# Earlier copies of the transform's sums, and a column stage in three fp32r products

**Profiler page.** The page is one execution under the profiler, slowest core; times in us unless marked ns, Lnnn a source line. Parts: engine busy times, 40 slices in busy tenths (PEclk is TensorE's granted clock), DMA queues, the critical chain, the costliest instruction groups (busy, mean ns, idle before and its releaser), DMA issues.

```text
span 1545.8 us, 21655 instructions
## 1 busy us (share of the span) xinstructions
PE 1412.2 (91%) x8728; PEld 1224.3 (79%) x8728; DVE 708.9 (46%) x1291; ACT 486.7 (31%) x887; POOL 320.3 (21%) x245
## 2 busy tenths in 40 slices
PE   5454679999999999999999999999999999999998
PEld 1233458999877788999887788999888988989998
DVE  0346325665343345765243345765234444444443
ACT  2213224433332324443333324443333222232222
POOL 1424104553220014542120014552120000000000
PEclk8677789999999999999999999999999999999999
DMA  8595344532322324441323324441321000000000
GB/s 260 145 279 160 99 120 134 148 109 61 109 79 89 113 70 137 134 118 48 94 73 92 111 74 132 134 119 47 93 60 45 29 28 28 1 28 28 21 15 21
DMA packets 93877, 142.42 MB, mean 92 GB/s; under 512 B 13113, under 2 KB 57097, under 8 KB 93649
## 3 DMA queue, kind: packets, MB, share of 16 engines
q1 hardware_dynamic: 93776, 141.03, 31.0%
HBM read 89.60 MB, written 51.38 MB: 91 GB/s over the span
## 4 chain that ended last, share of the span: by engine, by line
PE 88%; DMA 4%; ACT 2%; issue 2%; SPq 2%; DVE 2%; POOL 0%; ACTq 0%; DVEq 0%; POOLq 0%
PE all_bank L105 15%; PE all_bank L107 14%; PE all_bank L106 14%; PE all_bank L1010 12%; PE all_bank L1012 12%; PE all_bank L1011 12%; PE all_bank L987 3%; PE all_bank L944 2%; DVE pre_part_lo L753 1%; DMA pre_in<-a_scr 1%; SPq L310 1%; PE all_bank L924 1%; PE all_bank L923 1%; PE all_bank L1026 1%; DMA pre_v_raw<-in_moe_V 1%
## 5 line engine op out<-in xcount | busy, mean ns | idle before, releaser
L1010 PE MATMUL all_bank<-all_w_parts,all_hidden_hi 128*128 128x256 f32 x1568 | 450.6, 287 | 0.0
L622 ACT ACTIVATE all_hidden_hi<-all_bank 128x512 fp32r<-128x512 f32 (+1 forms) x400 | 235.6, 589 | 655.0 <-PE all_bank L107 654.9
L1012 PE MATMUL all_bank<-all_w_parts,all_hidden_hi 128*128 128x256 f32 x1568 | 439.9, 281 | 0.0
L1011 PE MATMUL all_bank<-all_w_parts,all_hidden_lo 128*128 128x256 f32 x1568 | 439.8, 280 | 0.0
L796 DVE SCALAR_TENSOR_TENSOR all_hidden_lo<-all_bank,all_hidden_hi 128x512 fp32r<-128x512 f32 (+1 forms) x400 | 271.6, 680 | 339.2 <-ACT all_hidden_hi L622 337.9
L105 PE MATMUL all_bank<-all_turned_lo,all_w_parts 128*128 128x512 f32 (+1 forms) x800 | 323.8, 405 | 2.6 <-DVE all_turned_lo L790 2.6
L107 PE MATMUL all_bank<-all_turned_hi,all_w_parts 128*128 128x512 f32 (+1 forms) x800 | 314.7, 393 | 0.0
L106 PE MATMUL all_bank<-all_turned_hi,all_w_parts 128*128 128x512 f32 (+1 forms) x800 | 313.5, 392 | 0.0
L1010 PEld LDWEIGHTS all_bank<-all_w_parts,all_hidden_hi 128*128 128x128 f32 x1568 | 295.8, 189 | 4.4 <-issue 4.4
L1011 PEld LDWEIGHTS all_bank<-all_w_parts,all_hidden_lo 128*128 128x128 f32 x1568 | 295.9, 189 | 3.9 <-issue 3.9
L1012 PEld LDWEIGHTS all_bank<-all_w_parts,all_hidden_hi 128*128 128x128 f32 x1568 | 295.5, 188 | 0.0
(11 more groups left out here) (100 smaller groups left out, 1303.0 us busy)
## 6 DMA issues: line engine op xcount, KB each, us to landing
all_tokens<-tokens_scr SPq DMA_DIRECT2D x24, 512.0 KB, 4.2
out_y<-all_tokens SPq DMA_DIRECT2D x24, 512.0 KB, 2.9
all_in<-in_x SPq DMA_DIRECT2D x42, 224.0 KB, 2.8
a_scr<-all_out SPq DMA_DIRECT2D x42, 224.0 KB, 2.2
all_in<-a_scr SPq DMA_DIRECT2D x42, 224.0 KB, 3.5
c_scr<-all_out SPq DMA_DIRECT2D x42, 224.0 KB, 2.4
all_in<-c_scr SPq DMA_DIRECT2D x42, 224.0 KB, 3.3
tokens_scr<-all_out SPq DMA_DIRECT2D x42, 224.0 KB, 2.2
```

Source lines behind the costliest of these rows:

```text
L622: act.activation(hidden_hi[:, m, 0:w], ring[e % 4][:, 0:w], ACT.Relu).then_inc(hi_done, 1)
L1010: pe.matmul(to, hidden_hi[:, m, token], lo, start=m == 0, stop=False)
L1011: pe.matmul(to, hidden_lo[:, m, token], hi, start=False, stop=False)
L1012: done = pe.matmul(to, hidden_hi[:, m, token], hi, start=False, stop=m == M - 1)
```

**Old kernel.**

| | us |
|---|---|
| median of 3 runs | 1549.59 (1547.2 to 1549.94) |
| profiled execution, its own time | 1547.59 |
| its span | 1545.8 |
| PE busy | 1412.2 (91%) |
| PE weight loads busy | 1224.3 (79%) |
| DVE busy | 708.9 (46%) |
| ACT busy | 486.7 (31%) |
| POOL busy | 320.3 (21%) |

**Task.**

```python
# attn: x (4, 3136, 256) fp32, filt_r/filt_i (1569, 256)
X = np.fft.rfft(x, axis=1)
y = np.fft.irfft(X * (filt_r + 1j * filt_i)[None], n=3136, axis=1)
# moe: U (3136, 32), V (32, 3136), w_ch1 (256, 1024), w_ch2 (1024, 256)
h = y.transpose(0, 2, 1) @ U @ V
u = y + h.transpose(0, 2, 1)
a = u + np.maximum(u @ w_ch1, 0.0) @ w_ch2
# moe2: g_ln (256), its own w_ch1, w_ch2
mu = np.mean(a, axis=-1, keepdims=True)
var = np.mean((a - mu) ** 2, axis=-1, keepdims=True)
xn = (a - mu) / np.sqrt(var + 1e-06) * g_ln
out = a + np.maximum(xn @ w_ch1, 0.0) @ w_ch2
```

**Patch.** ScalarE's copies of finished sums leave `transform` for a function `sums_out`, which is called at the head of each place, before that place's `round_hidden`. The column stage of batches 1 to 3 rounds its input on ScalarE and takes the rest on GpSimd, two places ahead, and multiplies in three fp32r products (`three`, as in the other stages) in place of one plain fp32 matmul; the matrix `w_1` is split once by VectorE. The parts use the two buffers `part_hi` and `part_lo` that the other two stages use. An input buffer of the column stage is free when it is split, and ScalarE and GpSimd start their transforms at place -2.

```diff
@@ -226,7 +226,7 @@
         v_all, v_tail = mem.sb("v_all", [128, PER_BATCH, NT, 128], F32R), mem.sb("v_tail", [128, 2, 128], F32R)
         t_all = mem.sb("t_all", [128, B * D], F32R)
         ident, copies = mem.sb("ident", [128, 128]), mem.sb("copies", [2 * RANK, 128])
-        w_1, w_4_hi, w_4_lo = mem.sb("w_1", [P, P]), mem.sb("w_4_hi", [P, P], F32R), mem.sb("w_4_lo", [P, P], F32R)
+        w_1_hi, w_1_lo, w_4_hi, w_4_lo = (mem.sb(n, [P, P], F32R) for n in ("w_1_hi", "w_1_lo", "w_4_hi", "w_4_lo"))
         g_both = mem.sb("g_both", [P, H, 2, RANK], F32R)
         gains = mem.sb("gains", [128, KB])
         bank = mem.banks()
@@ -242,7 +242,8 @@
             v_raw, v_tail_in = pre.sb("v_raw", [128, FULL]), pre.sb("v_tail_in", [128, 2, 128])
             a_f, a_w = pre.slots("f", [Q, 2, 2, D], n=A_FILTERS), pre.slots("w", [Q, 2, W], n=A_W)
             a_cross = pre.slots("cross", [Q, 2 * D], n=A_CROSS)
-            u_raw, w_turned, w_4 = pre.sb("u_raw", [P, H * RANK]), pre.sb("w_turned", [P, P]), pre.sb("w_4", [P, P])
+            u_raw = pre.sb("u_raw", [P, H * RANK])
+            w_turned, w_1, w_4 = (pre.sb(n, [P, P]) for n in ("w_turned", "w_1", "w_4"))
 
 
         direct = mem.slots("direct", [Q, 2 * D])
@@ -266,6 +267,7 @@
         raw_loaded, gains_loaded = mem.sems("raw_loaded", 4), mem.sem("gains_loaded")
         v_rounded, v_split, matrix_scaled, matrix_rounded, matrix_split = (mem.sem(n) for n in (
             "v_rounded", "v_split", "matrix_scaled", "matrix_rounded", "matrix_split"))
+        w_1_rounded, w_1_split = mem.sem("w_1_rounded"), mem.sem("w_1_split")
         w_4_rounded, w_4_split, g_summed, g_rounded, g_split = (mem.sem(n) for n in (
             "w_4_rounded", "w_4_split", "g_summed", "g_rounded", "g_split"))
         pads_cleared, cross_cleared = mem.sem("pads_cleared"), mem.sem("cross_cleared")
@@ -277,6 +279,7 @@
 
         columns_summed, columns_copied = mem.sem("columns_summed"), mem.sem("columns_copied")
         w_rounded, w_split, a_rounded, a_split = (mem.sem(n) for n in ("w_rounded", "w_split", "a_rounded", "a_split"))
+        columns_rounded, columns_split = mem.sem("columns_rounded"), mem.sem("columns_split")
         x_summed, multiplied, y_ready = mem.sem("x_summed"), mem.sem("multiplied"), mem.sem("y_ready")
         y_rounded, y_split, c_summed, c_copied = (mem.sem(n) for n in ("y_rounded", "y_split", "c_summed", "c_copied"))
         c_rounded, c_split = mem.sem("c_rounded"), mem.sem("c_split")
@@ -440,7 +443,7 @@
                 if n < IN:
                     return
                 if stage == 0:
-                    sp.wait_ge(columns_summed, item(b, i) + 1)
+                    sp.wait_ge(columns_split, item(b - 1, i) + 1)
                 elif stage == 1:
                     sp.wait_ge(a_split, item(b - 1, i) + 1)
                 else:
@@ -556,11 +559,10 @@
                 act.wait_ge(t_replicated, b + 1)
                 act.activation(half(t_all, b), s_bank[:, 0:D], ACT.Copy).then_inc(t_rounded, 1)
 
-            def transform(g):
+            def sums_out(g):
+
                 if g - 1 in DONE:
                     copy_t(DONE[g - 1])
-                if g - 3 in DONE:
-                    round_t(DONE[g - 3])
                 if g - 1 in COLUMNS:
                     b, i = COLUMNS[g - 1]
                     n = use(0, b, i)
@@ -573,6 +575,16 @@
                     act.wait_ge(out_stored[n % OUT], 16 * (n // OUT))
                     act.wait_ge(c_summed, item(b, i) + 1)
                     act.activation(b_out[n % OUT][:], t_bank[:P, :], ACT.Copy).then_inc(c_copied, 1)
+                if g - 1 in ROWS:
+                    b, i = ROWS[g - 1]
+                    n = use(2, b, i)
+                    act.wait_ge(out_stored[n % OUT], 16 * (n // OUT))
+                    act.wait_ge(rows_summed, item(b, i) + 1)
+                    act.activation(b_out[n % OUT][:], s_bank[:P, :], ACT.Copy).then_inc(rows_copied, 1)
+
+            def transform(g):
+                if g - 3 in DONE:
+                    round_t(DONE[g - 3])
                 if g - 2 in FREQUENCIES:
                     b, i = FREQUENCIES[g - 2]
                     k = item(b - 1, i)
@@ -580,6 +592,15 @@
                     if k >= 2:
                         act.wait_ge(c_summed, item(b, i) - 1)
                     act.activation(y_hi[k % 2][:], direct[k % 2][:], ACT.Copy).then_inc(y_rounded, 1)
+                if g + 2 in COLUMNS:
+                    b, i = COLUMNS[g + 2]
+                    n = use(0, b, i)
+                    act.wait_ge(in_loaded[n % IN], 16 * (n // IN + 1))
+                    if i >= PARTS:
+                        act.wait_ge(columns_summed, item(b, i) - PARTS + 1)
+                    elif b > 1:
+                        act.wait_ge(t_added, item(b, i) - PARTS + 1)
+                    act.activation(part_hi[i % PARTS][:], b_in[n % IN][:], ACT.Copy).then_inc(columns_rounded, 1)
                 if g + 2 in FREQUENCIES:
                     b, i = FREQUENCIES[g + 2]
                     n, k = use(1, b, i), item(b - 1, i)
@@ -590,8 +611,8 @@
                     act.wait_ge(in_loaded[n % IN], 16 * (n // IN + 1))
                     if i >= PARTS:
                         act.wait_ge(x_summed, item(b, i) - PARTS + 1)
-                    elif b > 1:
-                        act.wait_ge(t_added, item(b, i) - PARTS + 1)
+                    else:
+                        act.wait_ge(columns_summed, PAIRS * (b + 1) - PARTS + i + 1)
                     act.activation(part_hi[i % PARTS][:], b_in[n % IN][:], ACT.Copy).then_inc(a_rounded, 1)
                 if g + 2 in ROWS:
                     b, i = ROWS[g + 2]
@@ -602,13 +623,6 @@
                     else:
                         act.wait_ge(x_summed, PAIRS * (b + 1) - PARTS + i + 1)
                     act.activation(part_hi[i % PARTS][:], b_in[n % IN][:], ACT.Copy).then_inc(c_rounded, 1)
-                if g - 1 in ROWS:
-                    b, i = ROWS[g - 1]
-                    n = use(2, b, i)
-                    act.wait_ge(out_stored[n % OUT], 16 * (n // OUT))
-                    act.wait_ge(rows_summed, item(b, i) + 1)
-                    act.activation(b_out[n % OUT][:], s_bank[:P, :], ACT.Copy).then_inc(rows_copied, 1)
-
             def round_turned(x, c):
                 w = tiles(c) * 128
                 for k in range(KB):
@@ -623,9 +637,12 @@
 
             first_batch()
             round_turned("u", 0)
+            for g in range(-2, 0):
+                transform(g)
             for t in range(CHUNKS + 1):
                 g = PLACES * t
                 for p in range(4):
+                    sums_out(g + p)
                     if t < CHUNKS:
                         round_hidden("a", t, 2 * p)
                         round_hidden("a", t, 2 * p + 1)
@@ -633,8 +650,10 @@
                 if t:
                     round_turned("x", t - 1)
                 for i in range(4):
+                    sums_out(g + 4 + i)
                     transform(g + 4 + i)
                 for p in range(4):
+                    sums_out(g + 8 + p)
                     if t:
                         round_hidden("b", t - 1, 2 * p)
                         round_hidden("b", t - 1, 2 * p + 1)
@@ -645,6 +664,7 @@
                     if t < CHUNKS and i == 1:
                         act.wait_ge(var_ready, t + 1)
                         act.activation(dev[:, 0:tiles(t)], var[:, 0:tiles(t)], ACT.Sqrt).then_inc(dev_ready, 1)
+                    sums_out(g + 12 + i)
                     transform(g + 12 + i)
 
         @block.gpsimd
@@ -693,6 +713,12 @@
                     k = item(b - 1, i)
                     pool.wait_ge(multiplied, item(b, i) + 1)
                     pool.tensor_tensor(direct[k % 2][:], direct[k % 2][:], cross[:], ALU.add).then_inc(y_ready, 1)
+                if g + 2 in COLUMNS:
+                    b, i = COLUMNS[g + 2]
+                    n = use(0, b, i)
+                    pool.wait_ge(columns_rounded, item(b - 1, i) + 1)
+                    pool.tensor_tensor(part_lo[i % PARTS][:], b_in[n % IN][:], part_hi[i % PARTS][:].bitcast(F32),
+                                       ALU.subtract).then_inc(columns_split, 1)
                 if g + 2 in FREQUENCIES:
                     b, i = FREQUENCIES[g + 2]
                     n, k = use(1, b, i), item(b - 1, i)
@@ -716,7 +742,7 @@
                                        ALU.subtract).then_inc(c_split, 1)
 
             first_batch()
-            for g in range(PLACES * CHUNKS):
+            for g in range(-2, PLACES * CHUNKS):
                 transform(g)
 
         @block.vector
@@ -728,6 +754,10 @@
                 return dve.tensor_tensor(to_cross[IM:Q], x_sums[0:R, :], f[0:R, 1].rearrange("p u d -> p (u d)"), ALU.mult)
 
             def first_batch():
+                dve.wait_ge(w_1_loaded, 16)
+                dve.tensor_copy(w_1_hi[:], w_1[:]).then_inc(w_1_rounded, 1)
+                dve.wait_ge(w_1_rounded, 1)
```

(6 more changed lines are left out.)

**Predicted.** TensorE was taken to bound the kernel, waiting from 175 to 1200 us almost alone for ScalarE's copies. 40 us of waits + 7 of cheaper products - 4 given back = 43 us less: 1507 us, range 1497 to 1524.

**After the run.** New time over old: 0.9684, so faster.

The changed kernel takes 1499.45 us (median of 4 runs, 1499.27 to 1500.62), the kernel before 1548.75 us beside it: a ratio of 0.9684, with a 95% interval of 0.9667 to 0.9701, or 49.3 us less. The forecast was 1507 us, within 1497 to 1524. Against 1549.59 us, the time it started from, it expected 43 us less, and so 6.3 us too little.

The account below looks back on a forecast made before the run.

Parts of the forecast that it names:

- A wait costs more than its idle time: TensorE's waits ahead of column items: each costs 1.48 us between neighbouring matmuls, where the trace shows 1.26 us.
- refilling: 0.22 us added to each TensorE wait for a copy, on top of the wait the trace shows.
- ten such waits: Column waits for copies outside the first step's bare places: ten vanish, some 15 us less.
- Three fp32r products for one fp32 product: Column stage: three products take 0.70 us against 0.87 us, 0.17 us less each, 7 us over 42 items.
- 4 us given back in the first step: First step's bare places: a second ScalarE instruction of 0.6 us chained between items costs about 4 us.
- the 15 row waits: TensorE's waits for copies ahead of row items vanish: 21.6 + 3.3 = 25 us less.
- The feared slowdown: Rounding ahead of hidden rounding delays feed-forward groups over 1 us at 42 column items: about 1556 us; slower, chance 0.03.

**Why the prediction was right, and too small.**

**The main cause.** In the kernel before, the items of the row and column stages of the Fourier transform share one bank of PSUM, and ScalarE emptied it behind the two roundings of hidden activations of the same place (the program is a row of places, each with some feed-forward matmuls and at most one item). TensorE finished the two groups of feed-forward matmuls of that place, waited for the rounding of the last and then for the copy, and only then could start the item. With the copies moved to the head of the place and nothing else changed, the kernel took 1506.83 us against 1548.92: 42.1 of the 49.3 us. The waits, 21.6 us before rows and 18.1 us before columns, fell to 6.8 us, all in the bare places of the first step, which have no feed-forward matmuls. There the copy had never stood behind such roundings; these waits, 6.7 us before, stayed.

**A wait costs more than its idle time: right.** The prediction added 0.22 us of refilling to each wait of 1.26 us. With the row stage's copies alone put back into the changed kernel, each of 15 waits cost 1.50 us in the steps between matmuls, 22.5 us in all, and the kernel took 23.2 us more (1522.64 against 1499.45 us). Of the 1.50 us, 1.42 lie between the last matmul ahead of the wait and the first behind it (1.66 us in place of 0.24) and 0.07 in the next step (0.30 in place of 0.23). About 0.16 us of the excess over the idle time is no more than the way idle time is counted, from the end of a record of 0.39 us whose successor would have started after 0.23; so the size was right, while the name "refilling" is shown for 0.07 us at most. Putting the column stage's copies back as well added 14.1 us (1536.75 us). The prediction counted ten such waits, taking five of 15 to be in bare places; six were, and nine came back, 13.3 us at 1.48 us each.

**Three fp32r products for one fp32 product: right.** The prediction had 0.87 us for the fp32 product and 0.70 us for three fp32r ones, 7 us for 42 items. The traces after 240 us show 0.86 to 0.87 and 0.70 to 0.71 us, and adding the three-product stage, with its earlier freed input, to the earlier copies took 7.4 us (1506.83 to 1499.45 us). That this is so near 7 us is in part luck: in the traces 3.6 us of it lie behind the first step, where 28 items at 0.16 us would give 4.5, and 3.1 us in the first step, where 14 would give 2.2. The page "TensorE: Matmul & The Clock Gate" of the Trainium skill (section "Back-to-back issue gap") gives N/2.4 + 2.5 ns, about 216 ns for 512 columns, as the gap of a single matmul at full clock, and about 131 ns for each in a sustained stream with weight loads. The steps in these traces, with a weight load each, are 0.23 us, and the measurement decides.

**The step that failed: 4 us given back in the first step.** The prediction reasoned that the second ScalarE instruction per item, a rounding of 0.6 us, would lengthen the chain of copy and product in the bare places of the first step, by 4 us in all. The chain did grow. First the changed kernel, then the kernel before:

```profile
212.70 0.40 PE L107 MATMUL all_bank<-all_part_hi,all_w_hi 112*112 112x512 f32 x1
213.19 0.63 ACT L603 ACTIVATE all_part_hi<-all_in 112x512 fp32r<-112x512 f32 x1 [1.17 <-PE all_bank L107]
213.72 0.58 ACT L571 ACTIVATE all_out<-all_bank 112x512 f32<-112x512 f32 x1
214.45 0.74 PE L105 MATMUL all_bank<-all_part_lo,all_w_hi 112*112 112x512 f32 x1 [1.35 <-ACT all_out L571]
```

```profile
213.97 1.08 PE L944 MATMUL all_bank<-all_in,all_w 112*112 112x512 f32 x2 [0.84 <-ACT all_out L569]
...
216.42 0.60 ACT L569 ACTIVATE all_out<-all_bank 112x512 f32<-112x512 f32 x1 [2.60 <-DMA a_scr<-all_out]
217.16 1.08 PE L944 MATMUL all_bank<-all_in,all_w 112*112 112x512 f32 x2 [1.63 <-ACT all_out L569]
```

With the rounding ahead of the copy TensorE waited 1.35 us, without it 0.84. But only four items of the bare places have a rounding ahead of their copy, which makes some 2 us (an estimate from these rows, 4 x 0.5). Against these stood a gain that the prediction did not count. In the kernel before, the copies there waited 6.5 us, in three waits, for the stores that free their output buffers (2.60 us in the row above, where TensorE waited 1.63 us), and in the changed kernel not at all. So TensorE's waits for copies in the bare places went only from 6.7 to 7.3 us: 0.6 us back, and not 4. The whole first step became 6.6 us shorter (67.05 to 60.47 us), where the terms of the prediction for it add up to 4.3: the three waits of 1.48 us outside the bare places (4.4 us) and 14 items at 0.16 us (2.2 us), less 0.6 us, account for 6.0 of it.

Why the stores were no longer waited for is shown in part. In the bare places before, the load of a later item waited in SyncE's queue for this item's product and the store of the last copied sums stood behind it, leaving 2.2 us after its copy began; the change frees the input when it has been split, two places ahead, and the store leaves after 0.6 us. With this one wait put back, 1.6 us of waiting for stores reappeared and TensorE's waits grew by 0.6 us, to 7.9; the kernel then took 1501.15 us, 1.7 us more, which is not separated from the changed kernel's time. The rest of the 6.5 us did not come back, and what took it away no run shows. The first step's lengths (62.25 us with the wait put back) differ by 1 us without an edit in it (60.47 us in the changed kernel, 59.47 us in the one with the row copies put back, which has the same first step), and its clock was below full speed for a part of it in every kernel, so they do not settle the size either.

**The term that was left out: TensorE's clock.** The prediction costed the 15 row waits by their idle time and 0.22 us each, 25 us. Five of the 15 were 1.78 us long, because the copy stood behind the rounding of the next row's input as well, and after three of them TensorE's granted clock fell from 2.4 to 1.2 GHz (0.77, 0.50 and 0.88 of full speed in the three stretches of 2 us from 744 us on, for the first of them). With the row copy moved ahead of that rounding, and still late, all waits were 1.26 us, the clock stayed at full speed from 240 to 1200 us, and the kernel took 6.3 us less (1542.92 against 1549.22 us). The two traces differ in just the five steps with such a wait: by 0.5 to 0.6 us where the clock had stayed full, and by 2.0 to 2.1 us in the three where it had fallen. So about 4.5 us of clock were left out of the prediction, nearly as much as it came out too high after the first step (42.4 us measured there, 38.6 forecast). The same page of the Trainium skill, in the section "A second HAM failure mode: psum-queue depth-cycling", tells of a TensorE that idles for moments between groups of matmuls on cycled PSUM banks, often enough that its clock swings between half and full. This trace agrees only in that the clock fell behind idle time between groups: it fell three times from 240 to 1200 us, behind single waits of 1.78 us, and not behind the 16 of 1.26 us.

**The sums.** The column stage as three products with late copies gave 12.2 us, and the early copies alone 42.1 us. Together they would be 54.3 us, and the change gave 49.3: the two share the 6.3 us of rounding order and clock, since both move the row copy ahead of the rounding. The 1.3 us that are left lie within the spread of the first step.

**The feared slowdown** (ScalarE held up at each column item by the rounding that now stands ahead of the hidden ones, 1556 us) did not come: with the roundings in place TensorE is busy for all of 240 to 1200 us.

**What to carry to other kernels.**

When two engines hand one buffer back and forth once per place, the instruction that frees it belongs at the head of the freeing engine's place, where its input has long been ready, and not behind work that depends on the other engine's present place: this alone was worth 42 us of 1549. Count a TensorE wait by the distance between the matmuls around it (1.48 us where the idle time read 1.26), and look at the granted clock behind the longest waits. A wait in a queue of DMA issues also holds the stores behind it (a store left 3.3 us after its copy began, and 0.6 us without the wait); here it was worth 1.7 us, which the times do not separate from nothing.

**What the runs showed that was not expected.**

- TensorE's granted clock fell to half behind three of five waits of 1.78 us, and behind none of the ten row and six column waits of 1.26 to 1.27 us after 240 us; nor behind any of the 15 to 21 such waits in the traces of three other kernels. In the bare places of the first step, where waits of 0.8 to 1.7 us follow each other closely, it fell in every kernel. What tells the three from the other two of 1.78 us is open.
- The fp32 product of 112x512 costs 0.87 us of TensorE, as much as 3.7 steps of an fp32r product of the same width (0.233 us), so that three fp32r products are cheaper by 0.16 us only.
- A rounding of 0.6 us between two ScalarE instructions lengthened a TensorE wait by 0.52 us (1.26 to 1.78 us) and, with the clock, cost the kernel 6.3 us at five places.
